# Splitting the first pair of heads in three pieces, and sharing the splits and biases out anew

## The diff under test

It does five things.

- The first pair is loaded and split in three pieces of 256 queries and 320 keys (`PIECE`), each enough for two blocks. ACT makes the high parts of all three. DVE makes the low parts of pieces 0 and 1, and POOL those of piece 2 (`split_third`, counted by `lo_third`). TensorE waits for one piece ahead of each second group.
- Piece 1 is split on ACT and DVE ahead of their branches into the attention's code. On DVE piece 0 is split before the last two steps of `dist`, piece 1 behind them. On ACT piece 2 is split behind the two biases and ahead of the first exponentials.
- The biases of heads 2 to 7 are made on ACT, two in each of pairs 0 to 2, in blocks 1 and 3. The slopes that POOL wrote for its own multiplication are now written in the path that isn't taken.
- POOL splits the later pairs by thirds: cast, low part of k, low part of q for a piece, then the next piece. `parts` counts 9 for a pair, and TensorE waits for three more ahead of each second group. ACT casts q in thirds, in blocks 2, 3 and 4 of the pair before, instead of at once in block 0.
- SP issues two loads more, of the pieces.

ACT's program in the first pair, before. q_parts and k_parts are the split q and k, PR the exponentials, PT the transposed copies.

The core of the diff:

```diff
             def scores(g):
-                if t == 0:
-                    if n == 0:
-                        pe.wait_ge(lo_first, 2)
+                c, within = divmod(t, 2)
+                if within == 0:
+                    if n > 0:
+                        pe.wait_ge(parts, pieces_up_to(n, c))
+                    elif c < 2:
+                        pe.wait_ge(lo_first, 2 * (c + 1))
                     else:
-                        pe.wait_ge(parts, 3 * n)
-                if g == 2:
-                    pe.wait_ge(lo_first, 4)
+                        pe.wait_ge(lo_third, 2)
...
+            def split_piece(c):
+                act.copy(q_parts[:, 0, :, queries_of(c)], q_raw[0][:, :, queries_of(c)]).then_inc(hi_first, 1)
+                act.copy(k_parts[:, 0, 0, :, keys_of(c)], k_raw[0][:, :, keys_of(c)]).then_inc(hi_first, 1)
+
             act.wait_ge(qk_first, 32)
...
+            split_piece(0)
+            act.wait_ge(qk_second, 32)
+            split_piece(1)
+
+            def split_q(n, c):
                 act.wait_ge(qk_in[n % 2], 32 * (n // 2 + 1))
                 late_enough(act, qk_done, TB * (n - 1))
-                act.copy(q_parts[:, n % 2, :, :], q_raw[n % 2][:, :, :]).then_inc(q_hi, 1)
+                act.copy(q_parts[:, n % 2, :, queries_of(c)], q_raw[n % 2][:, :, queries_of(c)]).then_inc(q_hi, 1)
...
                         exponentials(g)
-                        if g == 0:
-                            split_rest()
-                        if g % TB == 0 and g // TB + 1 < PAIRS:
-                            split_q(g // TB + 1)
+                        n, t = divmod(g, TB)
+                        if t in CAST_Q_AT and n + 1 < PAIRS:
+                            split_q(n + 1, CAST_Q_AT.index(t))
+                        if t in BIAS_AT and 2 * n + 2 < H:
+                            prepare_bias(2 * n + 2 + BIAS_AT.index(t))
...
+                for c in range(PIECES):
+                    pool.tensor_copy(k_parts[:, par, 0, :, keys_of(c)], k_raw[par][:, :, keys_of(c)]).then_inc(parts, 1)
+                    pool.wait_ge(parts, pieces_up_to(n, c) - 2)
+                    low_part_of_k(par, c).then_inc(parts, 1)
+                    pool.wait_ge(q_hi, PIECES * (n - 1) + c + 1)
+                    low_part_of_q(par, c).then_inc(parts, 1)
...
             with pool.If(path(pool)):
-                for h in range(2, H):
-                    prepare_bias(h)
+                split_third()
                 for n in range(1, PAIRS - 1):
                     split_qk(n)
```

More of the change, by code:

```diff
@@ L69, in build @@
     STEP = GLOB + P
-    FIRST = 2 * STEP
+    PIECE = 2 * STEP
+    PIECES = TB // 2
+    CAST_Q_AT, BIAS_AT = (2, 3, 4), (1, 3)
     HALF = TB // 2
@@ L301, in width, with keys_of, queries_of, pieces_up_to @@
             return P if t == 0 else WIN
+        def keys_of(c):
+            return slice(c * PIECE, (c + 1) * PIECE)
+        def queries_of(c):
+            return slice(c * WIN, (c + 1) * WIN)
+        def pieces_up_to(n, c):
+            return 3 * (PIECES * (n - 1) + c + 1)
         def copied_by_dve(t):
@@ L439, in full_pool @@
             pool.wait_ge(v_in[0], 16)
+            for h in range(H):
+                last = pool.memset(slopes[:, h:h + 1], slope(h))
+            last.then_inc(f_const, 1)
             pool.iota(f_rel[:, :], [[-1, S]], base=0, channel_multiplier=1,
@@ L1126, in load_qk, with load_piece @@
             def load_qk(n):
[L1127 to L1130, removed]
+                sp.dma_start(k_raw[n % 2][:, :, :], kT[n, :, :, :]).then_inc(qk_in[n % 2], 16)
+                sp.dma_start(q_raw[n % 2][:, :, :], qT[n, :, :, :]).then_inc(qk_in[n % 2], 16)
+            def load_piece(c, landed):
+                sp.dma_start(k_raw[0][:, :, keys_of(c)], kT[0, :, :, keys_of(c)]).then_inc(landed, 16)
+                sp.dma_start(q_raw[0][:, :, queries_of(c)], qT[0, :, :, queries_of(c)]).then_inc(landed, 16)
             def load_v(n):
@@ L1147, in _ @@
                             sp.wait_ge(lo_first, 4)
-                        late_enough(sp, parts, 3 * n)
+                            sp.wait_ge(lo_third, 2)
+                        late_enough(sp, parts, pieces_up_to(n, PIECES - 1))
                         load_qk(n + 2)
@@ L1332, in _ @@
                 for h in range(2):
-                    act.activation(bias[:, h, :], dist[:, :], ACT.Copy, scale=slope(h)).then_inc(bias_first, 1)
+                    prepare_bias(h)
+                act.wait_ge(qk_in[0], 32)
+                split_piece(2)
                 for g in range(GROUPS + TURN_LAG):
@@ L1418, in score @@
                     head = 2 * n + h
[L1419 to L1422, removed]
+                    if t == 0 and head < H:
+                        dve.wait_ge(bias_ready, head + 1)
                     dve.tensor_tensor_reduce(TS[g % 3][:, h, 0:w], score_bank[g % 2][:, h * WIN:h * WIN + w],
@@ L1528, in _ @@
             with pool.If(path(pool)):
[L1529 to L1530 removed]
+                split_third()
                 for n in range(1, PAIRS - 1):
                     split_qk(n)
[L1533 removed]
+                pool.wait_ge(parts, pieces_up_to(PAIRS - 2, PIECES - 1))
                 keep_v_lo(pool)
                 split_qk(PAIRS - 1)
[L1536 removed]
+                pool.wait_ge(parts, pieces_up_to(PAIRS - 1, PIECES - 1))
             with pool.Else():
```

74 lines of the change are left out of this document (34 added, 40 removed).

## The program it belongs to

```
scores = q k^T / sqrt(64) - slope(h) * dist      (2 batches, 8 heads, 768 positions, 64 wide)
kept: the first n_global = 8 keys, and the n_local = 96 keys up to the query's own
a = softmax(scores);  x = a v
u = x + (x^T U V)^T;  u2 = u + relu(u w_ch1) w_ch2
each token goes to one of 8 experts (a gate, or the expert of the token before): p * relu(u2 w1[e]) w2[e]
```

## Baseline

| | us |
|---|---|
| median of three runs | 637.74 |
| profiled execution | 639.32 |
| its span | 637.6 |
| TensorE busy | 589.8 |
| VectorE busy | 267.7 |
| ScalarE busy | 240.2 |
| GpSimd busy | 129.0 |

### One profiled run, no edit

The page is one execution under the profiler, slowest core; times in us unless marked ns, Lnnn a source line. Parts: engine busy times, 40 slices in busy tenths (PEclk is TensorE's granted clock), DMA queues, the critical chain, the costliest instruction groups (busy, mean ns, idle before and its releaser), DMA issues.

```text
span 637.6 us, 9537 instructions
## 1 busy us (share of the span) xinstructions
PE 589.8 (92%) x3238; PEld 519.3 (81%) x3239; DVE 267.7 (42%) x564; ACT 240.2 (38%) x401; POOL 129.0 (20%) x132
## 2 busy tenths in 40 slices
PE   2899999999999999999999999645999999999995
PEld 1899898898889999899999999544787887888884
DVE  5366556634321121212212111784837178457321
ACT  4578777333211011111111101605735276537121
POOL 7979960000000000000000000002322232122121
PEclk9799999999999999999999999855999999999998
DMA  7688621442300000100001120525857159471110
GB/s 276 262 275 302 217 101 35 165 133 100 99 33 18 0 1 1 50 1 1 0 1 50 52 80 2 181 67 185 323 200 268 69 188 343 134 267 33 45 45 24
DMA packets 24708, 73.79 MB, mean 116 GB/s; under 512 B 2863, under 2 KB 3391, under 8 KB 24672
## 3 DMA queue, kind: packets, MB, share of 16 engines
q1 hardware_dynamic: 21584, 65.37, 29.1%
q0 software_dynamic: 2672, 7.62, 3.5%
q10 hardware_dynamic: 416, 0.33, 0.2%
HBM read 67.02 MB, written 7.34 MB: 117 GB/s over the span
## 4 chain that ended last, share of the span: by engine, by line
PE 82%; DVE 7%; issue 4%; POOL 3%; ACT 1%; DMA 1%; ACTq 1%; DVEq 0%; POOLq 0%
PE bank L461 62%; PE bank L1222 3%; PE bank L1234 3%; PE bank L1256 2%; PE bank L1255 2%; DVE wbuf L617 2%; PE bank L943 2%; PE bank L505 2%; PE bank L528 1%; POOL bias L1523 1%; PE bank L542 1%; PE bank L916 1%; ACT wbuf L613 1%; PE bank L882 1%; DMA xs<-mixed,take 1%
## 5 line engine op out<-in xcount | busy, mean ns | idle before, releaser
L461 PE MATMUL bank<-uT,wbuf 128*128 128x384 f32 x768 | 147.2, 340 | 0.0
L461 PE MATMUL bank<-wbuf,hid 128*128 128x512 f32 x576 | 145.2, 396 | 0.4 <-DVE hid L735 0.4
L461 PEld LDWEIGHTS bank<-uT,wbuf 128*128 128x128 f32 x768 | 136.2, 188 | 7.8 <-issue 3.0
L735 DVE SCALAR_TENSOR_TENSOR hid<-bank,hid 128x384 fp32r<-128x384 f32 x64 | 35.7, 558 | 208.6 <-ACT hid L698 208.6
L461 PEld LDWEIGHTS bank<-wbuf,hid 128*128 128x128 f32 x576 | 105.9, 188 | 21.3 <-issue 0.7
L698 ACT ACTIVATE hid<-bank 128x384 fp32r<-128x384 f32 x64 | 31.5, 492 | 230.6 <-PE bank L461 230.6
L461 PE MATMUL bank<-wbuf,xT 128*128 128x512 f32 x360 | 91.1, 403 | 1.7 <-DVE xT L1032 1.7
L461 PE MATMUL bank<-wbuf,hT 128*128 128x512 f32 x360 | 89.7, 398 | 2.5 <-DVE hT L1050 2.3
L461 PEld LDWEIGHTS bank<-wbuf,xT 128*128 128x128 f32 x360 | 68.4, 194 | 15.9 <-issue 2.1
L461 PEld LDWEIGHTS bank<-wbuf,hT 128*128 128x128 f32 x360 | 65.3, 188 | 16.2 <-DVE wbuf L617 2.2
L1074 POOL IOTA rev<- 128x96 f32 x1 | 0.3, 294 | 302.7 <-PE bank L461 302.7
(11 more groups left out here) (175 smaller groups left out, 638.1 us busy)
## 6 DMA issues: line engine op xcount, KB each, us to landing
raw<-in_w_dram SPq DMA_DIRECT2D x32, 512.0 KB, 3.4
late_raw<-in_w_dram SPq DMA_DIRECT2D x32, 512.0 KB, 5.0
raw<-in_w_ch_dram SPq DMA_DIRECT2D x16, 512.0 KB, 3.8
k_raw<-in_kT_dram SPq DMA_DIRECT2D x7, 960.0 KB, 4.8
vs<-in_vw_dram SPq DMA_DIRECT2D x8, 715.0 KB, 4.4
q_raw<-in_qT_dram SPq DMA_DIRECT2D x7, 768.0 KB, 7.2
mixed<-x SPq DMA_DIRECT2D x12, 256.0 KB, 2.1
k_raw<-in_kT_dram SPq DMA_DIRECT2D x1, 640.0 KB, 5.2
```

Source lines behind the costliest of these rows:

```text
L461: last = pe.matmul(dst, lhs[a], rhs[b_], start=start and i == 0, stop=stop and i == 2)
L735: dve.scalar_tensor_tensor(hid[i % 2][:, 1, :], bank[3 + i % 2][:, 0:BN], 0.0, hid[i % 2][:, 0, :].bitcast(F32), ALU.max, ALU.subtract).th ...
```

## Forecast, written ahead of the run

The prediction took TensorE's two early stalls, for DVE and POOL, and slow-clock turns as what could give time. Group 8's gain of 8.35 less 0.8 made 7.5, so the median 637.7 goes to 630.2, within 627.8 to 634.

## Timing with the edit

Change in run time: -0.78%.

The changed kernel takes 632.07 us (median of five, 631.6 to 634.1) against 636.46 for the kernel before in the same set. The ratio is 0.9922, with a 95% interval of 0.9895 to 0.9949. Five more executions on another chip gave 631.2 to 634.8, so the median of all ten is 632.0. Two executions with a mean clock of 0.743 and 0.833, one of each kernel, took 752.8 and 683.2 and are left out everywhere. The kernel before was executed 71 times in all beside the experiments, with a median of 637.65 and a spread of 635.8 to 639.6. The gain is 5.6 us by these medians (0.9%) and 4.4 in the first set, where 7.5 was forecast. The profiled executions differ by 7.3: 639.32 and 631.98.

A forecast was written before the change was run, and what follows sets the result against it.

The forecast's parts named there:

- signs of being wrong: Clock falling behind group 1 or 5, TensorE waiting for POOL in pairs 2 to 4, or ACT waiting over 1.5 us.
- its bound of 1.5: At pair 1's load: the prediction is wrong if ACT waits over 1.5 us for it.
- The stall of 1: Ahead of group 2: TensorE's first stall shrinks from 4.24 us to 1, with 0.5 either way.
- 0.5 of delay: At pair 1's load: smaller rows make it 0.5 us later, at 14.9, between no delay and 1 us.
- The prediction's estimate of 6: At the start: by the page's 138 GB/s alone, pair 1 would land 6 us later and most gain would go.
- The 1.6 us between group 2 and group 6: ACT waits for pair 1's load, so its copy ends at 18.5, wanted at 16.9: 1.6 lost, between 0.8 and 2.6.
- the 3.4 of my sum: In turns 2 to 5: TensorE runs 3.4 us at the lower clock level, as before the change.
- rival (1): Behind the first stall: the clock comes back later, 6.7 us at the lower level, 1.7 lost, 631.9; 20%.
- 0.8 for ACT's casts and biases: In pairs 1 and 2: ACT's added work costs 0.4 us a pair, 0.8 in all, between 0 and 2.1.
- the margin of 1 that POOL has at group 10 outlasts the pairs: At group 10: POOL's pieces are there at 25.4 against 26.4, enough until the mixer's first matmuls lengthen TensorE's pairs.
- The price of a third: On POOL: k 1.55, q 1.28 and the cast 0.66, so 3.5 us a piece and at most 10.5 a pair.
- rival (4): In the early pairs: POOL becomes the pacemaker, a pair takes 13.1 us, and the kernel is slower at 640.8; 4%.

The follow-up runs named there:

- warmed kernel: The changed kernel with 16 matmuls of ones by ones into an unused bank ahead of TensorE's first scores: 632.12 us.
- the whole cast in block 0: The changed kernel with POOL splitting pairs 1 to 7 whole and ACT casting q whole in block 0: 636.05 us, ratio 0.9979 to the kernel before.
- warmed, with DVE's third: The changed kernel with pair 1 loaded in pieces, DVE making the low part of q's third piece, and 16 matmuls of ones ahead: 631.56 us.

## Afterwards

### Why the prediction was right, and where not

The forecast was 630.2 within 627.8 to 634.0, and 632.07 came. Its main mechanism was right: the first stall shrinks to 1, the second goes, and groups 6 and 7 run at the full clock. For the profiled execution its size was right too, 8.35 forecast and 8.45 measured at group 8, 7.5 and 7.3 at the end. Within that sum two terms were wrong and made up for each other. Of its signs of being wrong one came true: TensorE waits for POOL in pairs 2 to 4. ACT's wait for the load, 1.43, stayed just under its bound of 1.5.

- **The start.** Group 2 was put at 10.45 and started at 10.78; piece 1 was put at 6.8 and came at 7.6, and dist at 8.9 instead of 8.45. The stall of 1 was 0.89.
- **Pair 1's load** was given 0.5 of delay and came 0.9 later than in the first profile. No run shows that the small rows cost this. In the repeat of the kernel before, with rows of 2 and 2.5 KB, the load came at 15.30, and in the kernels with the three pieces ACT got it between 14.59 and 15.47. The prediction's estimate of 6 from "DMA: Bandwidth & Descriptors", section on the measured bandwidth, of the Trainium skill took the rate that the page gives for 64 KB, but the loads are of 256 and 320 KB, between the page's sizes. No such delay came.
- **The 1.6 us between group 2 and group 6.** Group 6 was put at 19.3 and started at 19.58. I gave all of the 1.6 to ACT. But TensorE worked at the lower level for 6.0 us instead of the 3.4 of my sum, which is rival (1); half of the 2.6 more, 1.3, is what that cost (an estimate from the two levels). ACT's share was some 0.2: turn 5 took 2.04 where a turn at the full level takes 1.81, and its products start right behind ACT's copy (the two rows below the list). The total was right by luck: the clock's term was 1.3 too small and ACT's 1.4 too large. The warmed kernel shows that ACT's wait would have cost about as much had the clock been full.
- **Pairs 1 and 2.** I charged 0.8 for ACT's casts and biases. TensorE didn't wait for ACT there at all. In its place came 1.0 of POOL's pace. The step that failed is "the margin of 1 that POOL has at group 10 outlasts the pairs". The price of a third was right (3.5 a piece, 10.5 a pair, measured 10.57), and TensorE's pair took 10.2, so POOL loses 0.4 on it in each pair. But the margin was 0.2 (POOL done at 25.97, group 10 at 26.14), as the load came 0.4 late and TensorE 0.3 early. It was a small form of rival (4).
- **From the profile to the median.** This is the mis-sized term. The sum took the slow stretch of 6.71 behind the second stall as a cost of every execution and carried the saving over to the median. The second profile of the kernel before shows none, with group 8 at 28.56. From there the change gains 5.4 at group 8 and 4.2 at the end (636.21 to 631.98); from the first it gains 8.5 and 7.3. The median lies between.

ACT's copy and the products behind it in turn 5 of the changed kernel:

```profile
18.05 0.56 ACT L1354 COPY PT<-bank 128x512 f32<-128x512 f32 x1
...
18.66 0.44 PE L1278 MATMUL bank<-vs,PT 128*128 128x65 f32 x2
```

### What to carry to other kernels

Two waits in a row on different engines hide each other. With whole pairs on POOL, a start that was 4.3 us earlier moved group 6 by 0.3; the thirds alone brought 3.1, the thirds and the start with the biases still on POOL 3.4, and all together 5.6. A test of one part alone reads its worth wrong. Where one engine's operation is split and its feeder's isn't, a ring of waits can close, as with whole pairs on POOL and late thirds on ACT, for 39 us. And a price for a clock that falls behind a stall belongs to one execution, so look at two profiles of the kernel before adding it to a median.

### What the runs showed of the hardware

In the two profiles of the kernel before, TensorE stood still for 2.87 us when it had been at the full clock since 17.9 and for 1.15 when it had been at the lower one until 21.2, ahead of the same group at 24.9. Behind the first stall the clock fell and behind the second it didn't (group 8 at 31.65 and at 28.56). The length of a stall at the full clock didn't decide alone: behind stalls of 1.15, 1.20 (the whole cast in block 0) and 1.50 and 1.75 (ahead of group 2 in two warmed kernels) the clock stayed, and behind 1.48 (the warmed kernel, 15.96), 2.22 (biases on POOL), 2.37 (warmed, with DVE's third) and 2.87 it fell. DVE and POOL, each with two SBUF operands, held each other up both ways: 0.68 became 1.91, and 1.27 became 1.73.
